# Order of the first calls on three engines of an attention kernel: q and k ahead of the first block of w3

## The diff under test

It reorders the first calls of three engines, the same eight on ScalarE, the same eight on VectorE, and the first four on TensorE. The calls themselves, GpSimd and the DMA queues are as they were. `load_w_out(1)` waits for both `w3_transposes(0, ...)`, and the load of the next q for `phi_sum(0)`.

```diff
 # ScalarE
-w3_part(0, 0); gate_exp(); w3_part(0, 1); make_identb(); phi_exp(0); q_part(0, 0); q_part(0, 1); k_part(0)
+make_identb(); q_part(0, 0); q_part(0, 1); k_part(0); w3_part(0, 0); w3_part(0, 1); gate_exp(); phi_exp(0)
 w_out_chunk(0); exponential(0, 0); w_out_chunk(1); ...
 # VectorE
-mask_block(); w3_rest(0, 0); make_gate(); w3_rest(0, 1); phi_sum(0); q_rest(0, 0); q_rest(0, 1); k_rest(0)
+mask_block(); q_rest(0, 0); q_rest(0, 1); k_rest(0); w3_rest(0, 0); w3_rest(0, 1); make_gate(); phi_sum(0)
 w_out_rest(0); maxima(0, 0); maxima(0, 1); maxima(0, 2); phi_norm(0); ...
 # TensorE
-w3_transposes(0, 0); w3_transposes(0, 1); q_transposes(0); k_transposes(0); scores(0, 0); scores(0, 1)
+q_transposes(0); k_transposes(0); w3_transposes(0, 0); w3_transposes(0, 1); scores(0, 0); scores(0, 1)
 scores(0, 2); scores(0, 3); w_products(0, 0); ...
```

## What the kernel has to compute

```python
# attention with a memory, B=2, H=8, S=576, D=64
scores = where(causal, -1e9, q @ k.T / 8); a = softmax(scores)
local = a @ v
q_p = where(q > 0, q, exp(q) - 1) + 1
mem_out = (q_p @ M_prev) / (q_p . z_prev + 1e-6)
g = 1 / (1 + exp(-beta))                       # one per head
x = g * mem_out + (1 - g) * local              # 1152 tokens x 512
# first block: w1, w2 512x1024, w3 1024x1024, w_out 1024x512
x = ((x @ w1) * (x @ w2)) @ w3 @ w_out
# second block: 4 experts, dense, w1 512x1024, w2 1024x512 each
out = sum_e p[:, e] * (relu(x @ w1[e]) @ w2[e])   # p: domain_probs, normalised
```

## Baseline

| | before |
|---|---|
| device time, median of 3 | 747.55 us |
| the profiled execution | 746.82 us, span 744.8 us |
| TensorE busy | 725.0 us (97%) |
| VectorE busy | 312.3 us (42%) |
| ScalarE busy | 241.4 us (32%) |
| GpSimd busy | 134.4 us (18%) |
| granted TensorE clock | 1.00 |
| the chain that ended last | TensorE 93%, GpSimd 3%, DMA 1%, VectorE 1% |

### Its profile

One profiled execution on the slowest core, in us unless ns is written; L12 is line 12 of the kernel. 1 busy time (PEld: TensorE's weight loads), 2 busy tenths in 40 slices (PEclk: granted clock), 3 DMA queues, 4 the chain that ended last, 5 costly groups with the idle time before them and its releaser, 6 DMA issues.

```text
span 744.8 us, 10320 instructions
## 1 busy us (share of the span) xinstructions
PE 725.0 (97%) x4056; PEld 664.4 (89%) x4056; DVE 312.3 (42%) x580; ACT 241.4 (32%) x527; POOL 134.4 (18%) x192
## 2 busy tenths in 40 slices
PE   3999999899999999999999999999999999999998
PEld 3788888789998999999998889998899988999886
DVE  5869778887654212223422215223143232242111
ACT  4656567776543212223322004221032310132000
POOL 1376475965740000100000000000000000000000
PEclk9999999999999999999999999999999999999999
DMA  4542333322001000012300202003021021010011
GB/s 141 173 110 75 92 83 95 78 78 55 19 1 57 1 0 1 1 33 82 114 1 28 85 0 86 26 0 108 5 56 56 0 70 42 8 48 0 28 42 56
DMA packets 44175, 37.94 MB, mean 51 GB/s; under 512 B 32752, under 2 KB 33776, under 8 KB 44144
## 3 DMA queue, kind: packets, MB, share of 16 engines
q1 hardware_dynamic: 42512, 36.18, 16.7%
q10 hardware_dynamic: 1632, 1.34, 0.6%
HBM read 35.15 MB, written 2.36 MB: 50 GB/s over the span
## 4 chain that ended last, share of the span: by engine, by line
PE 93%; POOL 3%; DMA 1%; DVE 1%; issue 0%; SPq 0%; ACTq 0%; ACT 0%; POOLq 0%
PE ps L1262 27%; PE ps L1273 26%; PE ps L1224 9%; PE ps L1237 7%; PE ps L1046 6%; PE ps L1054 4%; PE ps L1103 4%; PE ps L1150 3%; PE ps L1126 2%; PE ps L997 2%; PE ps L1139 1%; PE ps L1034 1%; DMA stage<-in_moe_w_dram 1%; POOL acc L481 1%; DMA m_sb<-in_M_prev_dram 1%
## 5 line engine op out<-in xcount | busy, mean ns | idle before, releaser
L1262 PE MATMUL ps<-xt_hi,wa_hi 128*128 128x384 f32 x384 | 128.3, 334 | 0.0
L1262 PE MATMUL ps<-xt_hi,wa_lo 128*128 128x384 f32 x384 | 128.3, 334 | 0.0
L1262 PE MATMUL ps<-xt_lo,wa_hi 128*128 128x384 f32 x384 | 128.3, 334 | 0.0
L737 ACT ACTIVATE ht_hi<-ps 128x384 fp32r<-128x384 f32 x96 | 47.3, 492 | 233.1 <-PE ps L1262 233.1
L1273 PE MATMUL ps<-wb_hi,ht_hi 128*128 128x512 f32 x288 | 112.1, 389 | 0.0
L1273 PE MATMUL ps<-wb_lo,ht_hi 128*128 128x512 f32 x288 | 112.1, 389 | 0.0
L1273 PE MATMUL ps<-wb_hi,ht_lo 128*128 128x512 f32 x288 | 112.0, 389 | 0.0
L967 DVE SCALAR_TENSOR_TENSOR ht_lo<-ps,ht_hi 128x384 fp32r<-128x384 f32 x96 | 53.4, 556 | 121.8 <-ACT ht_hi L737 121.8
L978 DVE SCALAR_TENSOR_TENSOR acc<-ps,dpe,acc 128x512 f32<-128x512 f32 x36 | 27.0, 751 | 154.1 <-PE ps L1273 154.1
L1262 PEld LDWEIGHTS ps<-xt_hi,wa_lo 128*128 128x128 f32 x384 | 72.1, 188 | 0.1
L1262 PEld LDWEIGHTS ps<-xt_lo,wa_hi 128*128 128x128 f32 x384 | 72.1, 188 | 0.1
(11 more groups left out here) (150 smaller groups left out, 1287.8 us busy)
## 6 DMA issues: line engine op xcount, KB each, us to landing
stage<-in_moe_w_dram SPq DMA_DIRECT2D x47, 512.0 KB, 3.6
out_dram<-acc SPq DMA_DIRECT2D x9, 256.0 KB, 2.0
q_sb<-in_q_dram SPq DMA_DIRECT2D x16, 128.0 KB, 2.4
v_sb<-in_v_dram SPq DMA_DIRECT2D x16, 128.0 KB, 2.9
k_sb<-in_k_dram SPq DMA_DIRECT2D x14, 128.0 KB, 2.4
stage<-in_moe_w_out_dram SPq DMA_DIRECT2D x3, 512.0 KB, 3.7
stage<-in_moe_w_dram ACTq DMA_DIRECT2D x1, 512.0 KB, 5.7
z_sb<-in_z_prev_dram SPq DMA_DIRECT2D x8, 64.0 KB, 3.9
```

Of the source, the lines that this page charges most:

```text
L737: act.activation(ht[0][:, ff * T + t * NC:ff * T + (t + 1) * NC], ps[:, j % 4, 0:NC], ACT.Relu)\
L1262: m = pe.matmul(ps[:, j % 4, 0:NC], wa[x][:, c * F + ff * P:c * F + (ff + 1) * P], xt[y][:, c * T + t * NC:c * T + (t + 1) * NC], start=c ...
```

## Expected

Data arrival, then a serial PE, ACT, DVE relay, was taken to bound the first 16 us, TensorE the rest. A lead of 2.1 - 0.5 = 1.6 us gave 747.55 - 1.6 = 745.95, about 745.9 us, range 743.9 to 748.0 us.

## Measured

The kernel needs nearly the same time, 0.16% less.

The changed kernel took 745.55 us (median of 20 runs, 744.75 to 747.02) against 746.69 us (20 runs, 744.86 to 748.07) of the kernel before: 1.14 us less. The ratio is 0.9984, 95% interval [0.9977, 0.9991], so it is faster by 0.1 to 0.2%. The profiled execution has a span of 743.8 us against 744.8.

The account below looks back on a forecast made before the run.

Parts of the forecast that it names:

- TensorE is the bound after the first 16 us, so a lead is kept to the end: Behind the first 16 us TensorE is busy 10.00 of 10.00 us (20 to 30 us); an early lead is mostly kept.
- VectorE's chain starts at about 8.5 us, the scores at about 11.3: At the start, transposing q from about 6.4 us lets VectorE begin 2.1 us earlier and the first scores 4.6 us earlier.
- VectorE's 6.4 us of work end at 15.4 us, a lead of 1.6 us: VectorE's first chain, with about 0.5 us of gaps, ends near 15.4 us instead of 16.98; lead 2.1 - 0.5 = 1.6 us.
- The lead is carried whole to the end: From VectorE's first chain to the kernel's end, the whole 1.6 us is kept: 747.55 - 1.6 = 745.95 us.
- the way to a loss: After TensorE's 2.5 us gap, slow matmuls and the second w_out chunk turn 1.5 us lead into 1 us loss; slower: 0.07.
- The load of the second w_out chunk as a danger: Early on, this load waits for the later w3 transposes and holds VectorE up; part of the way to a loss, 748.6 us.

## Review

### Why the prediction was right, and what it missed

The forecast was a gain too small to be of weight, 1.6 us; 1.14 us came, with the ratio at 0.9984 [0.9977, 0.9991]. That the size came out so near is in part luck, twice over. The forecast time of 745.9 us stood on 747.55 us for the kernel before, the median of 3 runs; over 20 runs that kernel took 746.69 us, and the same sum from there gives 745.1 us. And two misses of opposite sign partly cancel: the lead at the fourth score tile was 1.9 us where I had 1.6, and 1.06 us of it was lost again where I had nothing. The main cause of the measured outcome, as the two profiled executions show it (745.84 against 746.82 us): q lies in SBUF about 2 us before w3, TensorE now begins with it (at 6.86 us in place of 8.79), the fourth score tile is reached 1.9 us sooner, and 1.06 us of that is given back because TensorE runs at its lower clock (granted 0.50) while it works through the fifth to seventh tiles (3.27 us of unbroken matmuls where the kernel before takes 2.21).

Point by point:

- *TensorE is the bound after the first 16 us, so a lead is kept to the end.* Right for the part behind 25 us: the lead is 0.85 us at the eighth tile of the first step and 0.95 us at the last score tile, 180 us later. The span is shorter by 1.0 us.
- *VectorE's chain starts at about 8.5 us, the scores at about 11.3.* Measured 8.96 and 11.39 us. q landed some 0.4 us later in this execution; over all profiled executions it landed between 6.2 and 7.5 us, by GpSimd's first use of it.
- *VectorE's 6.4 us of work end at 15.4 us, a lead of 1.6 us.* They ended at 15.73 us in place of 16.98, a lead of 1.25 us. At the fourth tile it was 1.91 us all the same, since before, TensorE was busy with the slow first three tiles until 18.27 us, while the first exponential had begun at 17.15; in the new order these tiles are long done and the fourth follows the exponential at once.
- *The lead is carried whole to the end.* This is the step that failed. I took TensorE's time behind the fourth tile as fixed, but it has two speeds. In the changed kernel its matmuls reached the full level at 11.8 us, it stood still from 13.5 to 16.36 us for want of the first exponential, and from 16 to 22 us it was granted 0.50 of the clock; it was back at full speed at 22 us, the kernel before at 21.5 us, with less of its program behind it. I had put this down only as the way to a loss, with 2.5 us of cost together with the second w_out chunk; the gap was near the forecast (2.8 us for 2.5), the cost 1.06 us.
- *The load of the second w_out chunk as a danger.* It was the third chunk that mattered, and only behind the clock. Moving its load ahead of four q loads took ScalarE's wait for it from 1.44 to 0.27 us and left the time where it was (745.85 us). With TensorE filled with dummy transposes from the start the old order took 744.86 us and the new one 746.58 us: TensorE came to the seventh tile 1.4 us sooner in the new order, then stood still for 2.24 us, for exponentials that ScalarE could only start when that chunk had landed (its wait for it was 1.81 us), and became slow again.

What fits with this on the other side: 20 dummy transposes in TensorE's gap in the kernel before, and nothing else, took it from 746.53 to 745.24 us. The same kind of filler in the gap of the changed kernel gave 745.99 us, no gain: in the profiled execution the filler itself ran slow and held the fourth score tile back by 1.7 us. The 1.3 us of the old order with filler are as much as the reordering brought. Moving the first three maxima ahead of the w_out remainder on VectorE brought the fourth tile to 14.70 us but moved TensorE's stand-still behind that tile (2.14 us, for that remainder), and the time was that of the kernel before.

The Trainium skill says, in "TensorE: Matmul & The Clock Gate", section "Part 1: The HAM clock gate", that the half clock is the default and activity lifts it, and that the same kernel gets there after differing numbers of matmuls from run to run. The traces agree: the changed kernel and the one with transposes in its gap issue the same instructions up to 13.4 us, and in one the matmuls became fast at 11.8 us, in the other only at about 17.4 us (7 transposes in the 0.7 us from there, 7 in the whole microsecond before).

So the two profiled executions need not stand for all. A fall of the clock like that of the profiled one shows in the mean granted clock of a whole execution, 0.995 there. It was 0.995 or lower in 4 of the 20 executions of the changed kernel, with a median of 745.97 us against 745.50 us for the other 16, and in 27 of 54 of the kernel before (746.94 against 746.38 us), whose profiled execution has 1.000. A late first rise doesn't show in this number, so how lead and slow clock add up in the other executions isn't shown.

Left open: what share of the 1.06 us belongs to the stand-still and what to a late rise that would have come anyway. The changed kernel with the maxima moved had shorter stops and never got to full speed before 23.6 us. It was slow from the start, so it doesn't decide this. And whether the new order with both the clock and the load of the third chunk mended would keep its lead wasn't tried.

### What to carry to other kernels

An earlier start on the engine that bounds the kernel is worth what is left of it at the next point where that engine waits: follow the lead from wait to wait and write it down at each. Ahead of a stretch bound by TensorE, look at whether its matmuls there run at the lower clock: filling its idle time with dummy transposes gained as much here as the reordering (1.3 us), and the two together gained nothing that can be told from noise (745.99 against 746.53 us, and 746.58 against 746.84 with more filler). Before moving a call back on an engine (here the sum of phi), see which loads wait for it, and what stands behind them in the same queue.

### What the runs showed that I had not expected

- The granted clock in the windows doesn't show TensorE's slow start. In the kernel before it reads 1.00 from the first window on, while a 128x512 matmul takes 0.63 us at 19.7 us and 0.39 us at 22.1 us. Up to 30 us it read below 1 only where the matmuls had been fast before. The duration of one kind of matmul is the better sign.
- Stand-stills of 2.2 and 2.8 us were followed by slow matmuls: in the changed kernel the granted clock fell during the one of 2.83 us, in the new order with filler about 1.1 us after the end of the one of 2.24 us. After one of 1.96 us in the old order with filler the matmuls were still fast (the eight w3 transposes took 1.09 us, not 1.97).
- GpSimd's product of phi and z (128x640) took 1.54 us in the kernel before and 2.45 us in the changed one, where it runs beside VectorE's subtraction of two SBUF operands (the w_out remainder) instead of one that reads PSUM. It was 1.56 us in both other runs with the old order, and 2.45 to 2.47 us in all four others with the new order.

```profile
14.68 2.45 POOL L464 TENSOR_TENSOR k_sb<-acc,z_sb 128x640 f32<-128x640 f32 x1 [6.86 <-DVE acc L778]
```

- A load of 512 KB took 3.7 us to land in the kernel before (median of three), and 4.0 to 4.6 us for the third w_out chunk in the five runs with the new order, where the loads of the next k, or of the next q, are issued within 1.3 us behind it (2.6 us in the kernel before). Whether that is the cause wasn't tested.
